# Attention values with the probabilities stationary in quarters

## The edit

The probabilities become the stationary operand, in quarters of 32 columns, and the values with two columns of ones (66 columns in all) stream past them. Each quarter writes its own 32 partitions of one bank. The result has tokens in the partitions: VectorE takes sums and reciprocals, GpSimd divides, and TensorE turns the pair of heads by six transposes. Row scores get two pairs of banks, `turned` two banks instead of three, and nine tiles of probabilities are held. GpSimd makes the keys' low rows and the rows of the maxima. The clears, the loads of q and k and the first FFN weights go out in pieces behind units of a head. Chunks 0 and 1 are routed as the last chunk is, with quarters of fp32 activations stationary and the router's 16 columns streaming.

```diff
-    WIDE = S // 2 + 2
+    WIDE = D + 2
+    X_COLS = J * WIDE
+    BANK = 512
+    MAX_AT = BANK - P
+    X_BANKS = (6, 7)
+    PREP = 5
+    VALUE = 7
+    TURNED = (4, 6)
+    SCORES = 2
+    HELD = J + J // 2
...
-        probs = alloc(attn, "probs", [P, SLOTS, WIDE], F32)
-        vx = alloc(attn, "vx", [P, 2, J, P], F32)
+        probs = alloc(attn, "probs", [P, HELD, HALF], F32)
+        vx = alloc(attn, "vx", [P, 2, J, WIDE], F32)
...
+        def score_bank(i):
+            return i % SCORES * 2
+        def x_place(g, part):
+            return psum[:, PREP if g < PAIRS - 1 else X_BANKS[part], 0:HALF]
...
+            def load_piece(i):
+                m, c = divmod(i, PIECES)
+                if not 0 <= m < STAGES:
+                    return
+                up_view, down_view = weights_in(m)
+                dst, src = (raw1[:, m, c], up_view[:, c]) if c < DC else (raw2[:, m, c - DC], down_view[:, c - DC])
+                sp.dma_start(dst, src).then_inc(first_in[m], DMA)
...
+                behind(n, 3)
+                clear(3 * (n - 1))
+                for part in range(4):
+                    behind(n, 4 + part)
+                    if n + 3 < HEADS:
+                        load_row(n + 3, part)
+                behind(n, 8)
+                clear(3 * (n - 1) + 1)
+                behind(n, 9)
+                load_piece(2 * (n - 6))
+                behind(n, 10)
+                clear(3 * (n - 1) + 2)
+                behind(n, 11)
+                load_piece(2 * (n - 6) + 1)
...
+            def max_to_rows(m):
+                pool.wait_ge(v_summed if m else consts_pool, m or 8)
+                pool.wait_ge(max_copied, m + 1)
+                for half in range(2):
+                    if half:
+                        pool.wait_ge(max_rows, 2 * m + 1)
+                    tiles = slice(half * J // 2, (half + 1) * J // 2)
+                    full = (J, J // 2, P)
+                    nc.gpsimd.tensor_tensor(
+                        qa[TOP:ROWS, m % SLOTS, half * HALF:(half + 1) * HALF].rearrange("r (j q) -> r j q", q=P),
+                        max_low[:].rearrange("r (o q) -> r o q", o=1).broadcast_to(full),
+                        own_tile[0:J, tiles].rearrange("r (j o) -> r j o", o=1).broadcast_to(full), ALU.mult)\
+                        .then_inc(max_rows, 1)
...
+            def key_rows(m):
+                pool.wait_ge(max_rows, 2 * (m - 1))
+                pool.wait_ge(rows_hi, 2 * m + 2)
+                raw_k = raw_rows(m)[1]
+                nc.gpsimd.tensor_copy(kb[D:P, m % SLOTS], raw_k[D:P]).then_inc(keys_copied, 1)
+                pool.wait_ge(keys_copied, m - SLOTS + 1)
+                nc.gpsimd.tensor_tensor(kb[0:D, m % SLOTS], raw_k[0:D], ka[0:D, m % SLOTS].bitcast(F32), ALU.subtract)\
+                    .then_inc(rows_lo[1], 1)
...
+            def sum_values(n):
+                pool.wait_ge(v_in[n % 2], DMA * (n // 2 + 1))
+                if n:
+                    pool.wait_ge(v_summed, n)
+                else:
+                    pool.wait_ge(max_rows, 2)
+                chain.link(nc.gpsimd.tensor_tensor(v_three[:], vx[:, n % 2, 0:J // 2], vx[:, n % 2, J // 2:J], ALU.add))
+                chain.link(nc.gpsimd.tensor_tensor(v_two[:], v_three[:, 0], v_three[:, 1], ALU.add))
+                if n >= 2:
+                    pool.wait_ge(half_done, 2 * (n - 1))
+                nc.gpsimd.tensor_tensor(v_all[:, n % 2], v_two[:], v_three[:, 2], ALU.add).then_inc(v_summed, 1)
...
+            def divide(n):
+                pool.wait_ge(sum_ready, n + 1)
+                pool.wait_ge(max_rows, 2 * min(n + 2, HEADS))
+                pool.wait_ge(rows_lo[1], min(n + 4, HEADS))
+                if n % 2 == 0 and n:
+                    pool.wait_ge(prep_ready, prep[f"x {n // 2 - 1} 1"] + 1)
+                nc.gpsimd.tensor_tensor(x_nat[:, :, own(n)], x_sum[:, :, 0:D], x_inv[:].broadcast_to((P, J, D)),
+                                        ALU.mult).then_inc(head_out, 1)
...
+                if n and n + 2 < HEADS:
+                    key_rows(n + 2)
                 if n:
+                    divide(n - 1)
+                sum_values(n)
+                if n + 1 < HEADS:
+                    max_to_rows(n + 1)
+            divide(HEADS - 1)
...
-                if at >= SLOTS:
-                    pe.wait_ge(probs_ready, at - SLOTS + 1)
-                dst = bank(2 + at % SLOTS)[:, 0:HALF]
+                if c == 0:
+                    pe.wait_ge(max_rows, 2 * n + half + 1)
+                if at >= len(TURNED):
+                    pe.wait_ge(probs_ready, at - len(TURNED) + 1)
+                dst = bank(TURNED[at % len(TURNED)])[:, 0:HALF]
...
-                mm(psum[:, 5 + half, 0:WIDE], vx[:, n % 2, c], probs[:, at % SLOTS], start=(c == 0),
-                   stop=(c == J - 1)).then_inc(unit_done, 1)
...
+                for j in range(J // 2):
+                    to = half * J // 2 + j
+                    for c in range(J):
+                        if j == 0:
+                            pe.wait_ge(probs_ready, UNITS * n + half * J + c + 1)
+                        for first in range(0, P, QUAD):
+                            last = mm(psum[first:first + QUAD, VALUE, to * WIDE:(to + 1) * WIDE],
+                                      probs[:, (UNITS * n + half * J + c) % HELD, j * P + first:j * P + first + QUAD], vx[:, n % 2, c],
+                                      start=(c == 0), stop=(c == J - 1))
+                if half:
+                    pe.wait_ge(v_summed, n + 1)
+                    for first in range(0, P, QUAD):
+                        last = mm(psum[first:first + QUAD, VALUE, X_COLS:X_COLS + WIDE], ones_v[:], v_all[:, n % 2],
+                                  start=True, stop=True)
+                last.then_inc(half_done, 1)
...
+            def turn_x(g, part):
+                pe.wait_ge(head_out, 2 * g + 2)
+                if g < PAIRS - 1:
+                    pe.wait_ge(prep_free, prep[f"x {g} {part}"])
+                    pe.wait_ge(max_copied, min(2 * g + 4, HEADS))
+                for j in range(J // 2):
+                    last = nc.tensor.transpose(x_place(g, part)[:, j * P:(j + 1) * P], x_nat[:, part * J // 2 + j],
+                                               ident[:])
+                last.then_inc(prep_ready if g < PAIRS - 1 else x_turned, 1)
...
+                near, far = n + 1 < HEADS, n + 2 < HEADS
+                turned(n, 2)
+                turned(n, 3)
+                if far:
+                    similarity(n + 2)
+                if near:
+                    scores(n + 1, 3)
+                turned(n, 4)
+                turned(n, 5)
+                if near:
+                    scores(n + 1, 4)
+                turned(n, 6)
+                turned(n, 7)
+                if far:
+                    turn_onehot(n + 2)
+                if near:
+                    scores(n + 1, 5)
+                values(n, 0)
+                if near:
+                    turn_max(n + 1)
+                if far:
+                    scores(n + 2, 0)
+                turned(n, 8)
+                if n and n % 2 == 0:
+                    turn_x(n // 2 - 1, 0)
+                turned(n, 9)
+                turned(n, 10)
+                if far:
+                    scores(n + 2, 1)
+                turned(n, 11)
+                if near:
+                    turned(n + 1, 0)
+                if n and n % 2 == 0:
+                    turn_x(n // 2 - 1, 1)
+                if far:
+                    scores(n + 2, 2)
+                if near:
+                    turned(n + 1, 1)
+                values(n, 1)
...
-                elif f == AT_TURNED:
-                    turned_logits(p)
                 elif f == AT_LOGITS:
-                    logits_back(p)
+                    wait_apart(pe, pe_passed, slots_ready, LEAD + p)
+                    wait_apart(pe, pe_passed, yt_act, 2 * p + TPC // 2)
+                    wait_apart(pe, pe_passed, yt_dve, 2 * p + TPC // 2)
+                    for j in range(TPC):
+                        last = logits(j, j, 6)
+                    last.then_inc(logits_ready, 1)
...
-                if at >= SLOTS:
-                    act.wait_ge(unit_done, at - SLOTS + 1)
-                copy(probs[:, at % SLOTS, 0:HALF], psum[:, 2 + at % SLOTS, 0:HALF], ACT.Exp, scale=float(D) ** -0.5)\
+                if at >= HELD:
+                    act.wait_ge(half_done, (at - HELD) // J + 1)
+                copy(probs[:, at % HELD], psum[:, TURNED[at % len(TURNED)], 0:HALF], ACT.Exp, scale=float(D) ** -0.5)\
                     .then_inc(probs_ready, 1)
...
-                copy(less_sum[own(n)], psum[other(n), 5 + half, 0:HALF], ACT.Copy, scale=-1.0, bias=-1e-9)\
-                    .then_inc(sum_ready, 1)
-                act.wait_ge(sum_ready, 2 * n + half + 1)
-                copy(log_sum[own(n)], less_sum[own(n)], ACT.Ln, scale=-1.0).then_inc(log_ready, 1)
```

(197 more changed lines are left out.)

241 lines of the change are left out of this document (66 added, 175 removed).

## The program it belongs to

```python
def _attn_ref(q, k, v, centroids):          # q, k, v: (2, 8, 768, 64); centroids: (8, 16, 64)
    ...
    q_assign = np.argmax(np.einsum('bhsd,hcd->bhsc', q_n, c_n), axis=-1)
    k_assign = np.argmax(np.einsum('bhsd,hcd->bhsc', k_n, c_n), axis=-1)
    mask = q_assign[:, :, :, None] == k_assign[:, :, None, :]
    scores = scale * np.matmul(q, k.transpose(0, 1, 3, 2))
    scores = np.where(mask, scores, -1000000000.0)
    scores = scores - np.max(scores, axis=-1, keepdims=True)
    attn = np.exp(scores)
    attn = attn / (np.sum(attn, axis=-1, keepdims=True) + 1e-09)
    return np.matmul(attn, v).astype(np.float32)

def _moe_ref(x, w_in, w_out):               # x: (1536, 512); w_in: (512, 2048); w_out: (2048, 512)
    h = x @ w_in
    g = h * (1.0 / (1.0 + np.exp(-1.702 * h)))
    return (g @ w_out).astype(np.float32)

def _moe2_ref(x, w_gate, w_noise, noise, w1, w2):   # 8 experts, 512 x 1024 and 1024 x 512
    logits = x @ w_gate
    noise_scale = np.log1p(np.exp(x @ w_noise))
    noisy_logits = logits + noise_scale * noise
    top2 = np.argpartition(-noisy_logits, 2, axis=1)[:, :2]
    ...
        h = np.maximum(x[mask] @ w1[e], 0.0)
        out[mask] += top2_w[mask, k, None] * (h @ w2[e])
```

## Baseline

| | |
|---|---|
| median of 3 runs | 910.44 us (910.33 to 911.5) |
| the profiled execution's own time | 909.16 us |
| its span | 907.4 us |
| TensorE (PE) busy, whole span | 887.5 us, 98% |
| VectorE (DVE) / ScalarE (ACT) / GpSimd (POOL) busy | 523.3 / 431.7 / 143.4 us |
| granted TensorE clock, mean | 0.987 of full speed |

### One profiled run, no edit

One profiled execution on the slowest core, in us unless ns is written; L12 is line 12 of the kernel. 1 busy time (PEld: TensorE's weight loads), 2 busy tenths in 40 slices (PEclk: granted clock), 3 DMA queues, 4 the chain that ended last, 5 costly groups with the idle time before them and its releaser, 6 DMA issues.

```text
span 907.4 us, 12397 instructions
## 1 busy us (share of the span) xinstructions
PE 887.5 (98%) x4465; PEld 726.2 (80%) x4467; DVE 523.3 (58%) x968; ACT 431.7 (48%) x708; POOL 143.4 (16%) x149
## 2 busy tenths in 40 slices
PE   6999999999999999999999999999999999999996
PEld 4777777777777888878887887888888888888885
DVE  6687887887865544445544555734345343445363
ACT  4577767867778222335233523433434243424350
POOL 2012221211222000000500051510000000005062
PEclk8899999999999999999999999999999999999998
DMA  5124332341642422322533253546252544426474
GB/s 126 36 63 115 91 89 89 99 122 48 191 149 93 139 93 94 138 95 94 186 120 111 93 185 134 186 135 217 89 180 92 188 143 155 167 99 250 159 232 162
DMA packets 84305, 119.03 MB, mean 131 GB/s; under 512 B 19258, under 2 KB 47930, under 8 KB 84256
## 3 DMA queue, kind: packets, MB, share of 16 engines
q1 hardware_dynamic: 79328, 104.08, 35.8%
q0 software_dynamic: 4928, 14.35, 4.4%
HBM read 89.12 MB, written 29.39 MB: 131 GB/s over the span
## 4 chain that ended last, share of the span: by engine, by line
PE 95%; DVE 2%; DMA 1%; SPq 1%; issue 0%; ACT 0%; POOL 0%; POOLq 0%; DVEq 0%; ACTq 0%
PE psum L853 13%; PE psum L937 11%; PE psum L938 11%; PE psum L939 11%; PE psum L953 10%; PE psum L954 10%; PE psum L952 10%; PE psum L818 4%; PE psum L838 4%; PE psum L839 4%; PE psum L795 2%; PE psum L950 2%; PE psum L949 2%; PE psum L1137 1%; PE psum L807 1%; PE psum L1009 1%
## 5 line engine op out<-in xcount | busy, mean ns | idle before, releaser
L853 PE MATMUL psum<-probs,vx 128*128 128x386 f32 x384 | 156.2, 489 | 0.1
L952 PE MATMUL psum<-down_hi,hid_hi 128*128 128x512 f32 x384 | 150.8, 393 | 0.0
L953 PE MATMUL psum<-down_lo,hid_hi 128*128 128x512 f32 x384 | 149.8, 390 | 0.0
L954 PE MATMUL psum<-down_hi,hid_lo 128*128 128x512 f32 x384 | 149.7, 390 | 0.0
L1204 ACT ACTIVATE probs<-psum 128x384 f32<-128x384 f32 x192 | 90.7, 490 | 63.8 <-PE psum L839 61.3
L1390 ACT ACTIVATE hid_hi<-psum 128x448 fp32r<-128x448 f32 x64 | 35.0, 546 | 173.8 <-PE psum L939 173.8
L1517 DVE TENSOR_REDUCE neg_max<-psum 128x1 f32<-128x768 f32 x96 | 91.4, 956 | 28.4 <-PE psum L818 24.8
L1552 DVE TENSOR_TENSOR up_lo<-raw,up_hi 128x1024 fp32r<-128x1024 f32 x56 | 68.6, 1225 | 53.2 <-ACT down_hi L1239 53.2
L1895 DVE SCALAR_TENSOR_TENSOR hid_lo<-psum,hid_hi 128x384 fp32r<-128x384 f32 x64 | 35.6, 557 | 110.3 <-ACT hid_hi L1390 110.3
L838 PE MATMUL psum<-qa,ka 102*128 102x384 f32 x192 | 94.0, 489 | 0.5 <-DVEq L1530 0.5
L937 PE MATMUL psum<-sx_hi,up_hi 128*128 128x448 f32 x256 | 93.6, 366 | 0.2 <-DVE sx_lo L1654 0.2
(11 more groups left out here) (232 smaller groups left out, 1535.9 us busy)
## 6 DMA issues: line engine op xcount, KB each, us to landing
raw<-in_moe_w SPq DMA_DIRECT2D x64, 512.0 KB, 4.3
raw<-in_moe_w_in SPq DMA_DIRECT2D x24, 512.0 KB, 3.4
raw<-in_moe_w_out SPq DMA_DIRECT2D x24, 512.0 KB, 5.1
slot_x<-zeros SPq DMA_DIRECT2D x7, 1024.0 KB, 5.6
slot_rows<-slot_x SPq DMA_DIRECT2D x8, 768.0 KB, 6.8
raw_q<-in_q SPq DMA_DIRECT2D x30, 192.0 KB, 3.3
raw_k<-in_k SPq DMA_DIRECT2D x30, 192.0 KB, 3.7
slot_y<-y_sb SPq DMA_DIRECT2D x7, 768.0 KB, 3.7
```

Source lines behind the costliest of these rows:

```text
L853: mm(psum[:, 5 + half, 0:WIDE], vx[:, n % 2, c], probs[:, at % SLOTS], start=(c == 0), stop=(c == J - 1)).then_inc(unit_done, 1)
L952: mm(dst, hid_hi[:, held, cols], down_hi[:, slot, f % GP], start=(f == 0), stop=False)
L953: mm(dst, hid_hi[:, held, cols], down_lo[:, slot, f % GP], start=False, stop=False)
L954: return mm(dst, hid_lo[:, held, cols], down_hi[:, slot, f % GP], start=False, stop=(f == pieces - 1))
```

## Expected

TensorE was taken to bound the attention: 16.1 - 7.8 + 4.1 + 0.5 = 12.9 us a head, with waits 13.6, 2.5 less; 40 us over 16 heads plus about 1 from routing gave 869 us, 80% range 855 to 888.

## On the chip

Change in run time: +1.2%.

The changed kernel takes 919.44 us (917.57 to 921.46, 4 runs) against 910.38 us: the ratio is 1.0117 [1.0095, 1.0139], so it is 1.2% slower. All of it lies in the attention. TensorE starts the FFN (first product of `xt_hi`) at 296.8 us instead of 285.7; from there to the experts it takes 283.8 us against 284.2, so routing two chunks in quarters moved nothing that can be seen.

The account below looks back on a forecast made before the run.

Parts of the forecast that it names:

- That TensorE set the pace before: Attention heads, 100 to 280 us: TensorE busy nearly all the time and setting the pace, 16.1 us a head.
- That VectorE and ScalarE would not take its place: Attention heads: VectorE falls from 13.1 to 10 us a head, ScalarE from 11.9 to about 9; neither replaces TensorE.
- The cost of values in quarters: Value products on TensorE: 296 records at 0.014 us if four quarters overlap, 4.1 us a head instead of 7.8.
- The strongest case named for a slower end: Value products: quarters overlap only 1.6-fold, values cost 10.5 us a head, about 962 us; any slower end given 0.05.
- That the issuing of instructions is not the limit at 14 ns a record: Value products: old routing started 128 records within 1.1 us, 8.6 ns each, so issue does not limit 14 ns.
- The wait for the keys' rows: Early in a head, similarities wait for GpSimd's copy and subtraction, about 3.8 us; 0.3 us a head added.
- The clock: TensorE in the attention heads: granted clock read as 1.00 before; the sum has no term for a lower clock.
- The waits for two banks of turned scores: Attention heads: two turned banks instead of three add waits, 0.4 us a head.

Follow-up runs that it names:

- The first edit: Value products take the probabilities in halves of 64 columns instead of quarters of 32, against the changed kernel: 914.93 us, 1.0069 of the kernel before.

## Looking back

### Why the prediction was wrong

The main cause of the measured 919.4 us: the new value products save 3.4 us a head (4.4 instead of 7.8) of the 3.7 that were forecast, but they are so many and so short that TensorE outruns the arrival of its own code, and at the start of most heads it also waits for the keys' low rows that GpSimd now makes; after such stops TensorE's clock falls to half, for 3.4 us a head. Halving the number of value instructions and giving the keys' rows back to VectorE, with all the rest of the change kept, took the kernel to 890.7 us, 28.8 us less and 2.0% below the kernel before. A head then takes 15.2 us instead of 17.5: TensorE is idle for 0.6 us of it instead of 1.4, and busy for 14.6 instead of 16.2, as no part of these heads runs at half clock.

No one step makes up the whole miss. Forecast were 13.6 us a head. The two causes together are worth 2.4 us a head, and with both removed the head is still 1.6 us longer than forecast, mostly by waits that were put too low; 890.7 us also lies above the range that was given.

Point by point:

- **That TensorE set the pace before** was right. It was busy throughout the heads at full clock. The head was read a little short, 16.1 us where the ends of the heads give 16.4, since the stretch of 180 us that was counted takes in shorter heads at the end (the last but one takes 14.2 us).
- **That VectorE and ScalarE would not take its place** was right: forecast were 10 and 9 us a head, and 61.9 and 51.9 us busy in 100 us make 10.8 and 9.1.
- **The cost of values in quarters**, 4.1 us a head instead of 7.8, was right within its size: 4.4 us, 15.3 ns a record against 13.9. Four quarters do overlap. The strongest case named for a slower end, that they overlap only 1.6-fold and the time is 962 us (a sum that leaves out the forecast's own 0.7 us of waits a head), did not come: the kernel got slower, but not in that way.
- **That the issuing of instructions is not the limit at 14 ns a record** is the step that failed first. It was read from 128 records that ran in 1.1 us, which is one short burst; it says how fast instructions leave when they are there. A head now has 576 instructions for values, in two blocks of 288 that last 2.2 us each. Code comes in packets of 16.4 KB, some 260 instructions, that take 1.1 us each: 40 packets in the attention instead of 10. Between 62 and 272 us TensorE started no product for 0.9 us or more ten times, seven times by issue (it waited for nothing that the profile shows) and three times for the keys, 1.1 us a head in all, and there were shorter stops beside them. Each of the seven ended 1.2 to 1.5 us after a code packet did. So did, after 1.2 to 1.6 us, all 35 stops by issue of over 0.5 us in the attention of the three other kernels with quarters, and the two kernels with halves have no such stop. With 34 streamed columns instead of 66 and the same code, the idle time by issue before the value products rose from 29.6 to 43.0 us and the kernel gained 8 us of a possible 29.
- **The wait for the keys' rows**, put at 0.3 us a head, had the right mechanism. GpSimd's copy and subtraction take 1.2 and 1.8 us, less than the 3.8 forecast; TensorE waited up to 1.3 us for them, 0.4 us a head on average. What was left out is what a wait does next: with the keys' low rows made by VectorE alone the kernel took 906.9 us, 12.5 us less.
- **The clock** was not in the sum at all: its cost was put at nothing, without a reason, from a kernel in which TensorE never stood still. In the changed kernel it halved eight times between 45 and 275 us, each time 0.5 to 2.3 us after TensorE had been idle: six times for the keys (0.2 to 1.2 us idle) and twice by issue (1.0 and 1.1 us). Not every stop is followed by a fall: the longest two by issue, at 71 and 182 us, left the clock at 1.00. With halves, where the long waits are those for the keys, all nine falls followed such a wait; with the keys' rows by VectorE and 34 columns, all eight followed or fell into a stop by issue. Eight products of zeros put where TensorE waits for the keys removed every fall in the middle of the attention; TensorE's busy time without them fell by 1.4 us a head, but the kernel stayed at 919.1 us. The Trainium skill, "TensorE: Matmul & The Clock Gate", section "HAM oscillation — how this bites in real kernels", tells of a like effect for waits on DMA: after the pause between two groups of products the engine is throttled again, and the next group starts at half rate. The trace agrees that pauses bring the lower level, here with waits for another engine and for code in place of DMA; here the fall came only some products after the pause.
- **The waits for two banks of turned scores**, put at 0.4 us a head, were also too small. With both causes removed a head takes 15.2 us, where 16.4 - 7.8 + 4.4 + 0.5 makes 13.5 (the 0.5 are 0.25 us of transposes and 0.2 of products of ones). Of the 1.7 us between them, TensorE is idle for 0.6. Its loads of stationary columns waited 1.4 us a head for the exponentials, the one-hots and the row maxima and another 0.9 by issue, partly while earlier products still ran; no run parts these, and a third bank was not tried. The first kind was in full view of the order of work, which now has all of the keys' products with the queries, the row scores and the similarities between two blocks of values; the long fp32 products no longer stand between them to cover an exponential of 0.49 us or a maximum of 0.95 us.

The two causes were not additive. Halves alone gave 4.5 us, the keys' rows by VectorE alone 12.5, both 28.8. With the code's stops gone TensorE reached the keys sooner and waited longer for them, 0.8 us a head instead of 0.4, and the clock fell more than before (4.3 us a head at half clock instead of 3.4). The first edit alone would have passed for a small effect. Whether the code arrives too late because other transfers delay it, or only because a block is used up in about 2 us, was not tried; the length of the code packets (1.1 us in the median before and after) gives no sign of the first.

### What to carry to other kernels

Count instructions beside the columns when products are split for overlap: here quarters and halves of the stationary operand stream equally fast (4.4 us a head), and the halves need half the instructions. A burst in a trace shows how fast an engine can issue, but not that it can keep on; compare the instructions in a block and its length with the packets of the instruction queue, and look whether the stops end at a fixed time behind a packet. And price a new wait on TensorE's path twice, once for itself and once for the clock that it may cost, and try suspected causes together as well as alone, since one can hide behind the other.

### What the runs showed of the hardware that was not expected

- The instruction queue can hold TensorE up in straight code: 288 loads and products in 2.2 us outran packets of 16.4 KB that take 1.1 us, with stops of up to 2.0 us. All 42 stops by issue of over 0.5 us in four kernels ended 1.2 to 1.6 us after a packet did.
- Undisturbed fp32 products of 66 columns start 14.5 ns apart on quarters of the array and 29.7 ns apart on halves. By the rate of the 386-column products each would take an estimated 56 ns alone, so four and two of them overlap nearly in full. With 34 columns on quarters they start 8.7 ns apart.
- With TensorE busy for over 90% of the time, idle times of 0.2 to 1.2 us were followed 0.5 to 2.3 us later by the half clock, for 3.4 us of each 17.5 in all. Products of zeros where TensorE waits for the keys kept the clock at 1.00 between 45 and 290 us, but they did not make the kernel faster (919.1 us against 919.4): 0.7 us of them a head took half of the 1.4 us that the clock gave back, and the rest was lost at the start and the end, at the start before the first of them ran.
